# Another order for the first loads, exponentials and weight sums of an attention and two-MLP kernel

### What does this kernel compute?

```python
mask_local = (rel >= 0) & (rel < 32)
mask_strided = (rel >= 0) & (pos[None, :] % 32 == pos[:, None] % 32)
scores = np.where(masks[None], scale * q @ k.T, -1e9)      # heads 0-3 local, 4-7 strided
attn = np.exp(scores - scores.max(-1)); attn /= attn.sum(-1) + 1e-9
x = (attn @ v).reshape(1152, 512)
h = np.maximum(x @ w_in, 0); x = h * h @ w_out             # 512 -> 2048 -> 512
p = probs / (probs.sum(-1) + 1e-9)
out = sum(p[:, e:e+1] * (np.maximum(x @ w1[e], 0) @ w2[e]) for e in range(4))
```

### Which lines change?

Three lists are reordered; no operation is added or removed. In the load queue the queries and keys of the fifth pair are issued before the third pair's values, without first waiting for the fourth pair's queries and keys, and the fourth pair's values after the fifth pair's queries and keys have landed. On ScalarE the third pair's exponentials come ahead of the first weight conversion. On VectorE the third pair's sums of exponentials come ahead of the first weight sums, and the fourth weight sum goes from before the fourth pair's `recip` to behind the fifth pair's subtraction.

```diff
@@ load queue (SyncE)
             landed_a(4)
+            load_qk(4)
+            landed_qk(3)
             load_v(2)
-            landed_qk(3)
-            load_qk(4)
             landed_v(1)
             load_qk(5)
+            landed_qk(4)
+            load_v(3)
             landed_v(2)
-            load_v(3)
-            landed_qk(4)
             load_qk(6)
             landed_qk(5)
             load_qk(7)
@@ ScalarE
             pT_copy(0, 1)
+            exps(2)
             wa_high(0, A11)
-            exps(2)
             att_out(0)
@@ VectorE
             scores_less(2)
+            recip(2)
             first_sum(S1)
             first_sum(S3)
-            recip(2)
             first_sum(S2)
             pair_t1(0)
             scores_max(3)
             scores_less(3)
-            first_sum(S4)
             recip(3)
             pair_t1(1)
             scores_max(4)
             scores_less(4)
+            first_sum(S4)
             scores_max(5)
             recip(4)
             scores_less(5)
```

### What did one profiled run look like?

How to read it: one execution, slowest core, us unless ns; L and a number is a source line. 1 busy time by engine, 2 the same in 40 slices (tenths; PEclk the granted TensorE clock), 3 DMA queues, 4 the chain that set the end, 5 groups by cost and what they waited for, 6 DMA issues and landing times.

```text
span 605.6 us, 12792 instructions
## 1 busy us (share of the span) xinstructions
PE 592.1 (98%) x4858; PEld 583.1 (96%) x4858; DVE 479.7 (79%) x814; ACT 353.1 (58%) x675; POOL 225.6 (37%) x181
## 2 busy tenths in 40 slices
PE   8899999999999989999999999999999999999996
PEld 6799999999999989999999999999999999999996
DVE  6787595746837898959987987987987987987795
ACT  2688373514523754466575676676676666667544
POOL 5697944550560746363203303303303303302000
PEclk9999999999999999999999999999999999999999
DMA  7853020220310211001102202202202202100005
GB/s 259 271 189 139 2 71 2 72 69 2 110 70 2 71 69 70 1 29 63 63 28 71 70 2 90 71 19 70 71 1 90 70 21 71 70 1 2 1 0 158
DMA packets 17500, 39.39 MB, mean 65 GB/s; under 512 B 2720, under 2 KB 2976, under 8 KB 17440
## 3 DMA queue, kind: packets, MB, share of 16 engines
q1 hardware_dynamic: 17360, 38.43, 18.8%
q10 hardware_dynamic: 80, 0.15, 0.1%
HBM read 36.19 MB, written 2.38 MB: 64 GB/s over the span
## 4 chain that ended last, share of the span: by engine, by line
PE 88%; DVE 6%; DMA 3%; issue 1%; SPq 1%; ACT 1%; ACTq 0%; DVEq 0%
PE ps L2039 29%; PE ps L2041 28%; PE ps L2040 28%; DMA k_buf<-in_k 3%; DVE fc_lo L1596 1%; PE ps L2027 1%; DVE h_raw L1590 1%; PE ps L1982 1%; PE ps L1995 1%; DVE acc L1635 1%; DVE acc L1623 1%; DVE acc L1655 1%; DVE t_form L1424 0%; DVE k_buf L1671 0%; PE ps L2207 0%
## 5 line engine op out<-in xcount | busy, mean ns | idle before, releaser
L2039 PE MATMUL ps<-xf_hi,wa_hi 128*128 128x288 f32 x672 | 199.8, 297 | 2.7 <-DVE xf_lo L1393 1.7
L2040 PE MATMUL ps<-xf_lo,wa_hi 128*128 128x288 f32 x672 | 198.2, 295 | 0.0
L2041 PE MATMUL ps<-xf_hi,wa_lo 128*128 128x288 f32 x672 | 197.7, 294 | 0.0
L2039 PE MATMUL ps<-fc_hi,wc_hi 128*128 128x288 f32 x448 | 132.9, 297 | 0.7 <-DVE ps L1655 0.5
L2040 PE MATMUL ps<-fc_lo,wc_hi 128*128 128x288 f32 x448 | 132.2, 295 | 0.0
L2041 PE MATMUL ps<-fc_hi,wc_lo 128*128 128x288 f32 x448 | 131.7, 294 | 0.0
L2039 PEld LDWEIGHTS ps<-xf_hi,wa_hi 128*128 128x128 f32 x672 | 125.9, 187 | 3.9 <-issue 3.4
L2041 PEld LDWEIGHTS ps<-xf_hi,wa_lo 128*128 128x128 f32 x672 | 126.5, 188 | 0.0
L2040 PEld LDWEIGHTS ps<-xf_lo,wa_hi 128*128 128x128 f32 x672 | 126.1, 188 | 0.0
L1596 DVE TENSOR_TENSOR fc_lo<-h_raw,fc_hi 128x576 fp32r<-128x576 f32 x112 | 84.7, 775 | 17.8 <-ACT fc_hi L1051 17.7
L2039 PEld LDWEIGHTS ps<-fc_hi,wc_hi 128*128 128x128 f32 x448 | 83.9, 187 | 1.4 <-issue 1.4
(11 more groups left out here) (126 smaller groups left out, 1013.9 us busy)
## 6 DMA issues: line engine op xcount, KB each, us to landing
raw_a<-in_wa SPq DMA_DIRECT2D x48, 256.0 KB, 3.6
raw_c<-in_wc SPq DMA_DIRECT2D x16, 512.0 KB, 4.1
raw_b<-in_wb SPq DMA_DIRECT2D x8, 512.0 KB, 5.1
q_buf<-in_q SPq DMA_DIRECT2D x8, 288.0 KB, 3.9
share<-shares_row SPq DMA_DIRECT2D x8, 288.0 KB, 3.1
result<-rows_out SPq DMA_DIRECT2D x12, 192.0 KB, 2.3
k_buf<-in_k SPq DMA_DIRECT2D x15, 144.0 KB, 3.7
v_loc<-in_v_near SPq DMA_DIRECT2D x4, 512.0 KB, 3.8
```

The lines of the kernel that those rows point to most:

```text
L2039: nc.tensor.matmul(dst, a_hi, b_hi, start=first, stop=False, skip_group_check=True)
L2040: nc.tensor.matmul(dst, a_hi, b_lo, start=False, stop=False, skip_group_check=True)
L2041: return nc.tensor.matmul(dst, a_lo, b_hi, start=False, stop=last, skip_group_check=True)
```

### How long did it take before?

| | |
|---|---|
| time, median of 3 runs | 608.58 us (607.62 to 608.89) |
| profiled execution: its own time, its span | 607.38 us, 605.6 us |
| TensorE (PE) busy | 592.1 us, 98% |
| VectorE (DVE) busy | 479.7 us, 79% |
| ScalarE (ACT) busy | 353.1 us, 58% |
| GpSimd (POOL) busy | 225.6 us, 37% |
| the chain that ended last, by engine | PE 88%, DVE 6%, DMA 3% |
| of this, the loads of keys | DMA k_buf<-in_k 3% |

### What was expected?

TensorE was taken to wait for data where the change acts, then to be the bottleneck almost to the end. 608.58 - 1.3 (earlier loads) + 0.1 (fourth weight sum) = 607.4 us, range 606.2 to 608.9.

### Did it help?

Change in run time: +0.3%.

The changed kernel takes 609.58 us (median of 11 runs, 608.71 to 611.24) against 608.39 us of the kernel before beside it (11 runs): a ratio of 1.003, 95% interval 1.0019 to 1.0042. The forecast was 607.4 us with a range of 606.2 to 608.9. The profiled execution of the changed kernel took 609.58 us, with a span of 607.7 us.

The account below looks back on a forecast made before the run.

Parts of the forecast that it names:

- "Nothing from" the third pair's earlier exponentials and sums: Third pair's exponentials ahead of the first weights: no gain, since TensorE stood on values and keys then, not on them.
- The gain from the loads: Fifth pair's loads issued up to 1.5 us sooner, shortening TensorE's 2.3 us wait for its keys: 1.3 us taken as gain.
- the sixth pair's keys: Loads keeping their place behind the same bytes: they may become TensorE's next wait and keep part of the gain.
- The fourth weight sum at its new place: On VectorE ahead of the fifth pair's sums: 1.03 us against 0.68 us slack, up to 0.35 us lost, 0.1 taken.
- The stated way to a slower kernel: Third and fourth pairs' values late, seventh pair's loads held: TensorE stands about 1.5 us longer, 610.1 us; chance of slower 0.11.

### Why was the prediction wrong?

The forecast was 607.4 us, 1.2 us faster; the kernel became 0.3% slower (ratio 1.003, 95% interval 1.0019 to 1.0042, as the other pairs of numbers behind a ratio here). **Main cause:** the third pair's sums of exponentials were moved ahead of the first weight sums on VectorE. That let GpSimd begin its normalisation of the third pair's probabilities at 16.82 instead of 17.80 us, so that GpSimd's instructions ran when two weight sums came up. These were held and took 1.77 and 1.74 us instead of 0.69 and 0.63. A small difference behind them on VectorE, which must clear the banks for TensorE's next outputs, came late, TensorE stood 2.48 us for it, and after that its clock fell to half. With that one line put back, and all else as changed, the ratio to the kernel before is 0.9992 (0.9977 to 1.0006); with only this move and that of the exponentials made, and the old load order, it is 1.0026 (1.0011 to 1.0041).

1. **"Nothing from" the third pair's earlier exponentials and sums: this step failed.** The prediction put the earlier exponentials at nothing because TensorE had not been waiting for them, and gave no word to the move of the sums on VectorE. It did not ask whom the earlier result sets going. GpSimd stood waiting for just this result (2.09 us in the changed kernel); it started 1 us earlier (1.4 us, counted from the start of the fourth pair's scores) and met the weight sums. In the order of before, the first three sums fell where GpSimd stood idle or began after them. The fourth sum met GpSimd there already: it started at 20.15 and took 1.03 us, ending at 21.18, 0.55 us after GpSimd's first low part of the weights (20.63). With only the third pair's exponentials and sums moved it fell where GpSimd was idle and took 0.68 us. So the price of such a meeting stood in the trace of the kernel before.

2. **The sums were held, not merely slowed by some load on memory.** With GpSimd's two low parts moved out of the way, and the loads as changed, the third sum took 0.68 us instead of 1.74, while the second, still under the normalisation, kept 1.77. How long a sum takes depends on how much of GpSimd's instruction is still to come: started 1.22 us before its end it took 1.77 us, started 0.48 us before it 1.03 us, and both ended 0.55 us behind it, about the time that a sum needs alone. The held sums have two operands in SBUF. The difference, with one of its two in PSUM, takes 0.45 us beside GpSimd and 0.44 with GpSimd idle; a sum of exponentials, with one operand, takes 0.83 us beside GpSimd (at 21.11 in the kernel before) and 0.84 with it idle. The Trainium skill, "SBUF — State Buffer", section "SBUF: two separate sides", says that a VectorE instruction with two SBUF inputs and a GpSimd instruction that reads SBUF need the same pair of ports, that whichever starts first has it to its end, and that the other is blocked. The trace agrees: the sum that started at 17.20 ended 0.55 us after the normalisation ended at 18.42, and the first sum, which started 0.16 us ahead of the normalisation, took its usual 0.63 us while the normalisation took 1.60 us. The fourth pair's, of the same size and with no sum beside it, took 1.28; in the kernel before the third pair's took 1.60 too, there behind the third sum, which also started 0.16 us ahead of it.

3. **TensorE's clock was left out of the sum, and by the traces it decides the sign.** From the start of the fourth pair's scores to that of the eighth pair's, the kernel before took 14.70 us and the changed kernel 15.84. Saved were waits of 2.26 us for the fifth pair's keys and 0.56 us for the second pair's values; new is the wait of 2.48 us for the difference. These nearly cancel (2.48 - 2.82 = -0.34 us). Then the granted clock fell to 0.50, the lower of its two levels, and six transposes took 1.54 us instead of 0.87, the masks of the fifth pair 0.88 instead of 0.53, its scores 1.84 instead of 1.29. These lengths overlap, so the cost is taken from starts: from the second pair's outputs to the masks behind the fifth pair's scores it took 5.28 us (21.26 to 26.54), against 3.81 before (18.91 to 24.98, less the wait of 2.26). That is 1.47 us, and -0.34 + 1.47 = 1.13 us is the 1.14 us between the two stretches but for 0.01. With the idle time filled by unread matmuls the clock stayed at 1.00, the stretch fell to 14.48 us, 1.36 us less, and the ratio to 0.9999 (0.9981 to 1.0017). That interval ends just below the changed kernel's, so the ratios alone part the two only narrowly. In all eleven executions of the changed kernel the mean granted clock was 0.994 to 0.997, in all twelve with the idle time filled 0.998 to 1.000. So without the fall of the clock the changed kernel would be about as fast as the one before; with it, it is slower.

4. **The gain from the loads was mis-sized: 1.3 us was put down, and what is left can't be told from nothing.** The mechanism was right: with the new load order alone TensorE did not wait for the fifth pair's keys. But the sixth pair's keys came next, and TensorE waited 1.27 us for them, as the prediction had named as possible; with everything changed but the sums it was 0.97 us. DMA engines were busy 83 to 96% of the time from 18 to 24 us before the change; that a load which goes ahead pushes the others back is argued from this. With the loads alone the ratio was 0.999 (0.9974 to 1.0007), about 0.6 us; the forecast (607.4 of 608.58, or 0.998) lies within that interval too. The stretch was 0.38 us shorter, but TensorE had waited 0.92 us for the fourth pair's keys just ahead of it.

5. **The fourth weight sum at its new place cost nothing in this trace; 0.1 us of at most 0.35 had been put down.** In the changed kernel it took 0.80 us there, since the 1.03 us it was priced at were partly time in which it was held; the fifth pair's normalisation ended at 32.13 and the transposes that need it began at 32.27 us without a recorded wait.

6. **The stated way to a slower kernel was another one.** It was values of the third and fourth pairs that come late and hold TensorE 1.5 us. With the new load order alone, which would show it, the kernel is not slower by its ratio, and TensorE has no recorded wait for these values. That the change came out slower, as this way had it, was thus by another cause.

Two things stay open. The changed kernel's trace also waits 0.64 us for the sixth pair's values, and that with the loads alone 0.69 us, but not the four other runs that share some or all of the change, so it is not settled whether this belongs to the change. And with the sums put back TensorE stands 0.68 us inside the fourth pair's outputs, for which the profile names no cause.

### What carries over to other kernels?

When an operation is moved forward, follow its result to the engine that waits for it, and lay that engine's earlier work over what VectorE does then: in these runs two-operand work in SBUF on VectorE and GpSimd's work did not run side by side, and a tuned order may be good just because the two take turns. An operation that is longer in one trace than in another is a sign of it: the waits listed for VectorE do not show it. Price a new wait of TensorE also with the matmuls behind it at half clock (here 1.5 us beside a wait of 2.48), not with the wait alone. In a load queue that is full, advancing one load can mainly choose which one is waited for next, as here.

### What was not expected of the hardware?

The clock fell after 2.48 us of idle time in the changed kernel, 1.2 us after work had begun again, and with a wait of only 1.42 us in the run with GpSimd's low parts moved, where it came down about 2 us after TensorE had started to work again (1.00 from 22 to 23 us, 0.97 from 23 to 24, then 0.50). In the kernel before it stayed at 1.00 through waits of 0.56 and 2.26 us in 18.4 to 23.8 us. So the length of one wait alone did not tell in these runs whether the clock falls.
